# The order of ACT's copies in an attention slot, and tile-by-tile copies of the last output rows

## The diff under test

In an attention slot, ACT now copies the scores of head i + 2 first and makes `short_of` of head i - 2 after it; before, the order was the other way. The arithmetic and the amount of work are the same. In the last `out_step` of the last group, PE signals after each tile's third product (`s_ol`), and ACT copies each tile's bank when its own signal is there, in place of one signal after all three tiles. The other groups are copied out as before.

```diff
             def slot(i):
                 n, h = divmod(i, H)
+                if i + 2 < NH:
+                    scores_out(i + 2)
                 if 0 <= i - 2 < NH:
                     short_of(i - 2)
-                if i + 2 < NH:
-                    scores_out(i + 2)
...
             def rows_out(g):
 
-                act.wait_ge(s_o, FC2 * (g + 1))
+                if g < NG - 1:
+                    act.wait_ge(s_o, FC2 * (g + 1))
                 for i in range(TG):
                     if g:
                         act.wait_ge(s_od[i], 16 * g)
+                    if g == NG - 1:
+                        act.wait_ge(s_ol, i + 1)
                     nc.scalar.activation(orow[i][:], bank(3 + i), ACT.Copy).then_inc(s_oe, 1)
...
                 for i in range(TG):
                     last = product(bank(3 + i), gh[m % GR][:, i * P:(i + 1) * P], gl[m % GR][:, i * P:(i + 1) * P],
                                    wh[sl][:, c:c + DM], wl[sl][:, c:c + DM], f == 0, f == FC2 - 1)
-                last.then_inc(s_o, 1)
+                    if m == NG * FC2 - 1:
+                        last.then_inc(s_ol, 1)
+                if m < NG * FC2 - 1:
+                    last.then_inc(s_o, 1)
```

More of the change, by code:

```diff
@@ L285, in fused @@
         s_oe = sem("out_rows_ready")
+        s_ol = sem("last_rows_summed")
         s_od = [sem(f"out_stored{i}") for i in range(TG)]
```

## What the kernel has to compute

```python
# attention: batch 2, heads 8, seq 576, head_dim 64
scores = scale * np.matmul(q, k.transpose(0, 1, 3, 2))
kth = np.partition(scores, -32, axis=-1)[..., -32:-31]
scores = np.where(scores >= kth, scores, -1e9)
attn = np.exp(scores - scores.max(-1)); attn /= attn.sum(-1) + 1e-9
x = attn @ v                                   # 1152 x 512 over all heads
# mixture: top 1 of E = 8, capacity 288, F = 1024
h = np.maximum(np.einsum('ecd,edf->ecf', disp, w1), 0.0)
y = np.einsum('ecf,efd->ecd', h, w2)           # rows go back, times gate_w
# dense: 512 -> 2048 -> 512
h = x @ w_in
P = a[0] + a[1]*h + a[2]*h**2 + a[3]*h**3
Q = 1.0 + abs(b[0])*abs(h) + abs(b[1])*h**2
out = (P / (Q + 1e-6)) @ w_out
```

## Where the time went without the edit

| | before |
|---|---|
| median of 3 runs | 792.28 us (792.05 to 793.22) |
| the profiled execution | 790.87 us, span 789.1 us, mean granted clock 0.988 |
| PE busy | 750.9 us, 95% |
| DVE busy | 664.5 us, 84% |
| ACT busy | 496.7 us, 63% |
| POOL busy | 368.5 us, 47% |
| waits of DVE for ACT's scores (line 784) | 7.0 us in 4 waits, the longest 3.5 us; the first stretch of 20 us has most of it, and from 20 to 310 us it is 1.3 us |

### One profiled run, no edit

The page is one execution under the profiler, slowest core; times in us unless marked ns, Lnnn a source line. Parts: engine busy times, 40 slices in busy tenths (PEclk is TensorE's granted clock), DMA queues, the critical chain, the costliest instruction groups (busy, mean ns, idle before and its releaser), DMA issues.

```text
span 789.1 us, 15796 instructions
## 1 busy us (share of the span) xinstructions
PE 750.9 (95%) x5482; PEld 700.7 (89%) x5482; DVE 664.5 (84%) x1677; ACT 496.7 (63%) x898; POOL 368.5 (47%) x540
## 2 busy tenths in 40 slices
PE   5899999999999999899999999999899999999997
PEld 4788899898888888789999999999779898998996
DVE  3999999999999999986666766675759998888885
ACT  6677777566677776474444444444547877677674
POOL 3746665554558785362000000000059778666764
PEclk8899999999999999999999999999999999999999
DMA  8640000800000203015475768686810002001001
GB/s 184 155 184 14 1 16 1 225 8 13 15 2 15 108 2 108 2 43 216 137 243 168 230 180 256 175 208 185 238 54 27 1 1 81 1 0 41 1 1 40
DMA packets 60811, 70.63 MB, mean 90 GB/s; under 512 B 21953, under 2 KB 40769, under 8 KB 60738
## 3 DMA queue, kind: packets, MB, share of 16 engines
q1 hardware_dynamic: 59298, 64.98, 28.6%
q0 software_dynamic: 1440, 4.72, 1.8%
HBM read 55.53 MB, written 14.16 MB: 88 GB/s over the span
## 4 chain that ended last, share of the span: by engine, by line
PE 58%; DVE 27%; DMA 5%; issue 5%; ACT 2%; POOL 2%; SPq 1%; DVEq 0%; ACTq 0%; POOLq 0%
PE bank L1564 16%; PE bank L1566 15%; PE bank L1565 15%; DVE best L801 9%; DVE pairs L803 6%; PE bank L1435 3%; DVE best L822 3%; DVE pairs L784 3%; DVE pairs L820 3%; DMA slots_out<-y_blocks 2%; PE bank L1411 2%; PE bank L1401 2%; DMA slot_rows<-slots_in 1%; DMA k_rows<-in_k 1%; DVE joined L831 1%
## 5 line engine op out<-in xcount | busy, mean ns | idle before, releaser
L1066 DVE RECIPROCAL r<-c 128x384 f32<-128x384 f32 x48 | 122.4, 2551 | 20.6 <-POOL c L740 19.7
L801 DVE MAX8 best<-pairs 128x8 f32<-128x288 f32 x288 | 116.8, 450 | 0.0
L1137 ACT ACTIVATE probsT<-bank 96x768 f32<-96x768 f32 x72 | 58.1, 807 | 90.8 <-PE bank L1418 88.4
L729 POOL DMA_INDIRECT x_rows<-slots_out,slot_index x9 | 10.5, 1165 | 210.2 <-DMA slots_out<-y_blocks 208.6
L1435 PE MATMUL bank<-v_rows,probsT 96*128 96x65 f32 (+1 forms) x960 | 105.8, 263 | 2.6 <-ACT probsT L1137 2.5
L1435 PEld LDWEIGHTS bank<-v_rows,probsT 96*128 96x128 f32 (+1 forms) x960 | 101.9, 181 | 6.8 <-ACT probsT L1137 5.6
L989 DVE TENSOR_TENSOR wl<-raw,wh 128x1024 fp32r<-128x1024 f32 x72 | 87.2, 1218 | 19.0 <-ACT wh L1245 18.9
L803 DVE MATCH_REPLACE8 pairs<-best,pairs 128x288 f32<-128x288 f32 x216 | 95.7, 450 | 0.0
L1262 ACT ACTIVATE hTh<-bank 128x288 fp32r<-128x288 f32 x64 | 26.4, 413 | 102.5 <-PE bank L1566 102.5
L629 POOL TENSOR_TENSOR pairs<-scores 128x288 int32<-128x288 int32 x72 | 57.5, 799 | 66.3 <-ACT scores L1123 66.0
L1245 ACT ACTIVATE wh<-raw 128x1024 fp32r<-128x1024 f32 x72 | 75.1, 1051 | 4.1 <-DMA raw<-in_moe_w_out 3.2
(11 more groups left out here) (160 smaller groups left out, 2195.5 us busy)
## 6 DMA issues: line engine op xcount, KB each, us to landing
raw<-in_moe_w SPq DMA_DIRECT2D x15, 2048.0 KB, 8.9
slots_in<-zeros SPq DMA_DIRECT2D x18, 256.0 KB
slots_out<-y_blocks SPq DMA_DIRECT2D x32, 144.0 KB, 8.1
raw<-in_moe_w_in SPq DMA_DIRECT2D x8, 512.0 KB, 8.0
slot_rows<-slots_in SPq DMA_DIRECT2D x28, 144.0 KB, 9.0
v_rows<-in_v SPq DMA_DIRECT2D x16, 144.0 KB, 4.2
out_rows<-out_rows SPq DMA_DIRECT2D x9, 256.0 KB, 2.4
q_rows<-in_q SPq DMA_DIRECT2D x8, 256.0 KB, 3.3
```

The source lines that it names most:

```text
L801: ins = nc.vector.max(best, cur)
L1066: nc.vector.reciprocal(rS[x][:], cS[x][:]).then_inc(s_d2, 1)
L1137: nc.scalar.activation(pT[x % 2][:], turned(x)[0:KP, 0:KJ * P], ACT.Exp, scale=SCALE).then_inc(s_ex, 1)
```

## A guess before measuring

The prediction took DVE to set the pace in attention (change worth 0 us) and the end to be on the path: 792.28 - 1.05 = 791.2 us, in a range of 790.3 to 792.0 us.

## On the chip

The kernel needs nearly the same time, 0.36% less.

The changed kernel takes 788.9 us (787.03 to 789.59, 6 runs) against 792.16 us (790.91 to 793.22, 6 runs) of the kernel before. The ratio is 0.9964, with a 95% interval of 0.995 to 0.9978: faster by 0.36%, some 2.9 us (1.7 to 4.0 us by the interval). The range of the prediction, 790.3 to 792.0 us, does not hold it.

A forecast was written before the change was run, and what follows sets the result against it.

The forecast's parts named there:

- The sum for attention is 0 us, give or take 0.3 us: Attention slots: DVE is busy all the time, so reordering ACT's copy and subtraction changes the time by 0 us, ±0.3 us.
- the four waits: Attention: DVE waits for ACT's scores only four times, 7.0 us in all, nearly all while the first heads fill in.
- Ending the copy sooner only adds to the spare time: Steady attention slot: the scores' copy already has 1.1 us spare before DVE; ending about 0.7 us sooner gains nothing.
- The subtraction moves back by 0.63 us and costs nothing: Attention slot: `short_of` ends near 205.2 instead of 204.5 us, before PE takes it up at 206.69 us; no cost.
- The rival built on it: Attention: ACT waits for late PE scores ahead of the subtraction, 0.05 us in 70 slots, 794.7 us; slower by over 0.2%: 0.06.
- Only the third copy remains behind PE, which saves 1.05 us, perhaps 0.1 us more: Last output step: two copies run under PE's products, saving 1.05 us; the last store may gain another 0.1 us.

## Looking back

### Why the prediction was wrong

The measured gain of 0.36% (788.9 us against 792.16 us, ratio 0.995 to 0.9978) has two causes. The first is the order of ScalarE's two steps in attention, the copy of the scores now ahead of the subtraction: with it alone the kernel took 789.88 us against 790.86 us, ratio 0.9979 (0.9968 to 0.999), so about 1.66 us. In the traces, where TensorE runs late, VectorE no longer waits for the copy of the scores behind a subtraction that has time (one such wait measured 0.94 us). The second is the tail: the way from the start of the last product to the end of the span went from 4.88 us to 3.59 us, 1.29 us less. The sum, 2.95 us, is 0.37%; but the tail's part is taken from traces, as its own timing, 790.79 us and ratio 0.9993 (0.9981 to 1.0005), is not clear of noise. Heads are counted below from 0 to 71 in the order of the slots.

- **"The sum for attention is 0 us, give or take 0.3 us": this is the step that failed.** It rested on VectorE being busy all the time and on 1.1 us of spare time in one slot, near 204 us of one profiled execution. Both readings hold for that slot, but not for all slots and not for all executions. In the trace before, one of the four waits was not at the start but at head 39, in the tile that mixes the two batches: VectorE came to its scores after 4.68 us and not 4.41 us, and with the new order alone it is 4.41 us. More of it lies in what that execution had not shown. With the old order and the tail's change alone, VectorE waited 0.40 us at head 6, near 37 us, and, after TensorE's clock had been down between 90 and 100 us (0.86 and 0.80 granted), 0.94 us at head 20 and 0.50 us at head 22. With the new order alone and the same loss of clock, attention was 1.68 us shorter from head 2 to head 71 (305.49 against 307.17 us): 0.86 us at head 20, 0.48 us at head 6, 0.27 us at head 39, and nothing at head 22, where VectorE still waited 0.47 us. With the new order in only four slots, those for heads 6, 20, 22 and 39, the kernel was as fast as before (ratio 1.0001, 0.9988 to 1.0015), and so it was with the new order in the 68 others (1.0003, 0.999 to 1.0017). Which slots bring the 1.66 us is thus shown by the traces in part and not by the times.
- **"Ending the copy sooner only adds to the spare time": true of the slot, wrong of the kernel.** In a steady slot the copy of the scores has 1.1 us to spare, and a copy that ends 0.6 us sooner brings nothing. At head 20 with the old order TensorE had the scores ready only at 98.42 us, and ScalarE, which takes its work in the order written, made the subtraction first and copied them from 99.31 us on; VectorE waited 0.94 us. With the new order the way from the exponentials to VectorE's step is 0.62 us shorter there, and the wait is gone.
- **"The subtraction moves back by 0.63 us and costs nothing": right for TensorE's use of it.** In a steady slot of the changed kernel the subtraction ends at 204.56 us (203.79 + 0.77) and TensorE takes it up at 206.18 us; the trace shows no wait of TensorE for it in any slot. (TensorE's waits for the exponentials, between 20 and 330 us, grew from 2.0 us in 5 waits to 3.2 us in 8; no run shows what they cost, and the kernel became faster all the same.) The rival built on it, 0.05 us lost in each slot and 794.7 us, fell with that.
- **"Only the third copy remains behind PE, which saves 1.05 us, perhaps 0.1 us more": the tail did get shorter, but the term was too small by 0.2 us and something else sets it.** The end is shorter by 1.29 us, and by 1.24 us in the kernel with the tail's change alone (788.6 - 784.96 = 3.64 us). The prediction counted ScalarE's copies behind the last product. From the end of that product to the end of the third copy it is 1.61 us before and 784.90 - 784.20 = 0.70 us after, which is 0.91 us and not 1.05 us; the other 0.37 us come from the stores, since from the end of the third copy to the end of the span it is 2.87 us before and 2.50 us after.

This is read from the DMA view of the stretch from 782 to 789 us, in 40 slices of 0.175 us (busy tenths of the engines), of the kernel before, of the kernel after and of the tail's change alone:

```profile
DMA  0000000000000000000000039999999999930000
```

```profile
DMA  0000000000000499989999999500000000000000
```

```profile
DMA  0000000000000000000069999999999920000000
```

The traffic of the three stores lasts about 2.2 us in all three, without a gap, and the span ends some 0.8 us behind it. It begins near 786.0 us before and near 784.3 us after, each time about 0.75 us behind the issue of the first store (785.28 and 783.53 us). In these traces the end thus follows the issue of the first store, and not the end of the third copy: before, that was 0.66 us behind the end of the last product (784.62 us), and after, 0.67 us ahead of it (784.20 us). These 1.33 us agree with the 1.29 us of the tail. So does the tail's change alone: issue at 784.70 us, traffic from 785.5 us, end of the span at 788.6 us.

- **The size of the range.** The sum started from 792.28 us, the median of 3 runs. Over 35 later runs the kernel before has a median of 790.86 us, lower by 1.4 us, which is more than the whole gain that was forecast. Those runs of the kernel before reach from 788.58 to 793.08 us on one chip, and their mean granted clock from 0.983 to 0.995: 792.06 us at 0.989 or less, 790.37 us above, in the median. With the new order alone the same two groups have 790.2 and 789.45 us, so they lie 0.75 us apart in place of 1.7 us (5 and 7 runs). A range worked out from one trace, in which the clock stood at 1.00 from 30 to 360 us, left this out. Why the clock falls in some executions and not in others stays open: in the window from 90 to 95 us TensorE was busy for the same 4.41 us with the fall and without it.

### What to carry to other kernels

When an engine takes its work in the order written, put first what another engine on the critical path waits for, and behind it what has time, even where a trace shows spare time for both: here the spare time was used up where TensorE was late. Judge such a change by the slots behind the tightest stretches and by more than one profiled execution, matched by the granted clock in the same windows, and not by one steady slot. Keep the order in all slots: with four slots alone a wait of 0.40 us came up at the next head, since TensorE had not caught up. At the end of a kernel whose last stores follow each other without a gap, count from when the first store is issued.

### What the runs showed of the hardware

- TensorE's granted clock fell to its lower level for a part of the stretch from 90 to 100 us in six of eight profiled executions (means of 0.66 to 0.80 in the window from 95 to 100 us), the changed kernel's among them, and stood at 1.00 in the other two, one of them the kernel before. I had read the clock of 1.00 in that one trace as a property of the kernel.
- What a fall of the clock costs depends on the order of another engine's work. Between head 19 and head 23, behind the fall, VectorE took 19.33 us with the old order and 18.44 us with the new one; with four slots changed alone, and the clock down in much the same place, it took 18.88 us, as part of the wait came up again one head later (4.75 us at head 21, against 4.43 us).
- POOL's waits for the copied scores, in the first 365 us, fell from 66.0 us in all to 45.1 us with the new order in 68 of the 72 slots, and the time did not change (ratio 1.0003): so large a change in the waits of an engine that was not on the path brought nothing here.
- Three stores of 256 KB each kept the DMA engines busy for about 2.2 us without a gap, whether their copies ended about 0.5 us or about 0.7 us apart, and the span ended some 0.8 us behind them, in all three kernels looked at.
